# Router logits of three token tiles at a time, with the gate weights held in the array as three 32-column tiles

## The diff under test

The gate weights lie in the array (padded from 8 to 32 columns with zeros), and the tokens move through. Three tiles of tokens are worked in turn, each into its own 32 partitions of one PSUM bank, for each of the four feature blocks. ScalarE copies the 96x128 result to SBUF; one slot later TensorE turns it back, and ScalarE copies the 8 wanted columns of each tile to `glog`.

```diff
-        wg = sb("wg", [P, KT, EXPERTS], F32)
+        wg = sb("wg", [P, KT, LOG], F32)          # LOG = 32
+        lgT = sb("lgT", [TB * LOG, P], F32)       # TB = 3
-        def logits_at(u, i):
+        def logits_at(u, i, later=0):
             for p in range(PAIRS):
-                t = PRODUCTS * (u - FIRST_X2[p]) + i - 5
-                if 0 <= t < TILES:
-                    return p, t
+                g, off = divmod(PRODUCTS * (u - FIRST_X2[p]) + i - 7 - later, TB)
+                if off == 0 and 0 <= g < TILES // TB:
+                    return p, g
+        def logits_bank(g):
+            return TB * g + TB - 1
+            constant(nc.gpsimd.memset(wg[:, :, EXPERTS:LOG], 0.0))
-            sc.dma_start(wg[:, :, :], w_gate.rearrange("(k p) e -> p k e", p=P)).then_inc(small_in, 16)
+            sc.dma_start(wg[:, :, 0:EXPERTS], w_gate.rearrange("(k p) e -> p k e", p=P)).then_inc(small_in, 16)
...
                 if at:
-                    p, t = at
-                    n = TILES * p + t
-                    sc.wait_ge(logits_done, n + 1)
-                    nc.scalar.activation(glog[:, n, :], ps[:, t, 0:EXPERTS], ACT.Copy).then_inc(glog_ready, 1)
+                    p, g = at
+                    sc.wait_ge(logits_done, TILES // TB * p + g + 1)
+                    nc.scalar.activation(lgT[:, :], ps[0:TB * LOG, logits_bank(g), 0:P], ACT.Copy).then_inc(lgT_ready, 1)
+                at = logits_at(u, i, 1)
+                if at:
+                    p, g = at
+                    n = TILES * p + TB * g
+                    sc.wait_ge(logits_turned, TILES // TB * p + g + 1)
+                    turned = ps[:, logits_bank(g), P:P + TB * LOG].rearrange("p (t e) -> p t e", t=TB)
+                    nc.scalar.activation(glog[:, n:n + TB, :], turned[:, :, 0:EXPERTS], ACT.Copy)\
+                        .then_inc(glog_ready, 1)
...
-                    dve.wait_ge(glog_ready, GT)
+                    dve.wait_ge(glog_ready, GT // TB)
...
                     if n and u <= MLP_UNITS:
-                        pe.wait_ge(glog_ready, TILES * (n - 1) + t + 1)
+                        pe.wait_ge(x2_ready, TILES * (n - 1) + t + 1)
+                        if t % TB == TB - 1:
+                            pe.wait_ge(glog_ready, TILES // TB * (n - 1) + t // TB + 1)
...
-            def logits(p, t):
-                n = TILES * p + t
-                pe.wait_ge(x2_ready, n + 1)
+            def logits(p, g):
+                n = TILES * p + TB * g
+                pe.wait_ge(const_ready, 10)
+                pe.wait_ge(x2_ready, n + TB)
                 for kt in range(KT):
-                    last = nc.tensor.matmul(ps[:, t, 0:EXPERTS], x[:, kt, n * P:(n + 1) * P], wg[:, kt, :],
-                                            start=kt == 0, stop=kt == KT - 1)
+                    for j in range(TB):
+                        last = nc.tensor.matmul(ps[LOG * j:LOG * (j + 1), logits_bank(g), 0:P], wg[:, kt, :],
+                                                x[:, kt, (n + j) * P:(n + j + 1) * P],
+                                                start=kt == 0, stop=kt == KT - 1)
                 last.then_inc(logits_done, 1)
+            def turn_logits(p, g):
+                pe.wait_ge(lgT_ready, TILES // TB * p + g + 1)
+                nc.tensor.transpose(ps[:, logits_bank(g), P:P + TB * LOG], lgT[:, :], ident[0:TB * LOG, 0:TB * LOG])\
+                    .then_inc(logits_turned, 1)
...
                     if at:
                         logits(*at)
+                    at = logits_at(u, i, 1)
+                    if at:
+                        turn_logits(*at)
```

More of the change, by code:

```diff
@@ L26 @@
 ROUNDS = 8
+LOG = 32
 BLK = 384
@@ L200, in moe_program @@
         logits_done = sem("logits_done")
+        lgT_ready = sem("lgT_ready")
+        logits_turned = sem("logits_turned")
         glog_ready = sem("glog_ready")
```

## What the kernel has to compute

```python
def _moe2_ref(x, w_gate, w1, w2):          # x is x2 here: 2304 x 512; w_gate: 512 x 8
    logits = x @ w_gate
    logits = logits - logits.max()
    P = np.exp(logits)
    for _ in range(8):
        P /= P.sum(1, keepdims=True) + 1e-09
        P /= P.sum(0, keepdims=True) + 1e-09
        P *= N / E
    for e in range(E):
        out += P[:, e:e + 1] * (np.maximum(x @ w1[e], 0.0) @ w2[e])
```

## The kernel as it stood

| what | value |
|---|---|
| time, median of 3 runs | 1992.48 us (1991.93 to 1992.6) |
| the profiled execution: its time, its span | 1989.33 us, 1987.5 us |
| TensorE matmul busy (PE) | 1968.2 us, 99% |
| TensorE weight load busy (PEld) | 1770.3 us, 89% |
| VectorE (DVE), ScalarE (ACT), GpSimd (POOL) busy | 791.5, 810.7, 1161.7 us |
| mean DMA traffic | 74 GB/s |
| logits matmuls, L1101 | 144 records, first start 208.6 us, last 493.1 us |
| copies of the logits, L626 | 18, 178 ns each |

### Its profile

The page is one execution under the profiler, slowest core; times in us unless marked ns, Lnnn a source line. Parts: engine busy times, 40 slices in busy tenths (PEclk is TensorE's granted clock), DMA queues, the critical chain, the costliest instruction groups (busy, mean ns, idle before and its releaser), DMA issues.

```text
span 1987.5 us, 26236 instructions
## 1 busy us (share of the span) xinstructions
PE 1968.2 (99%) x10396; PEld 1770.3 (89%) x10396; DVE 791.5 (40%) x1379; ACT 810.7 (41%) x1400; POOL 1161.7 (58%) x867
## 2 busy tenths in 40 slices
PE   8999999999999999999999999999999999999999
PEld 7898999998888988888888889888889888888888
DVE  4655556554454332334423333233432333323333
ACT  5644444444433344334443333343443443333332
POOL 2766466464656655666655666655666556666553
PEclk9999999999999999999999999999999999999999
DMA  9422122122222222212232222222223222222221
GB/s 245 117 65 79 49 66 78 49 66 63 64 64 64 72 78 64 64 64 64 77 104 64 64 64 66 82 66 64 64 64 103 78 64 64 64 64 78 71 64 43
DMA packets 174985, 146.44 MB, mean 74 GB/s; under 512 B 9728, under 2 KB 141840, under 8 KB 174864
## 3 DMA queue, kind: packets, MB, share of 16 engines
q1 hardware_dynamic: 174144, 144.74, 24.8%
q10 hardware_dynamic: 720, 0.03, 0.0%
HBM read 140.01 MB, written 4.72 MB: 73 GB/s over the span
## 4 chain that ended last, share of the span: by engine, by line
PE 97%; DVE 1%; DMA 1%; ACT 0%; issue 0%; SPq 0%
PE ps L1087 17%; PE ps L1086 17%; PE ps L1085 16%; PE ps L1059 15%; PE ps L1057 15%; PE ps L1060 15%; DMA qkv<-in_v 1%; PE ps L965 1%; PE ps L1101 1%; PE ps L948 1%; PE ps L1093 0%; PE ps L979 0%; PE ps L933 0%; DVE acc L904 0%; SPq L351 0%
## 5 line engine op out<-in xcount | busy, mean ns | idle before, releaser
L452 POOL TENSOR_TENSOR w1l<-raw,w1h 128x768 fp32r<-128x768 f32 x120 | 223.2, 1860 | 740.7 <-PE ps L1060 740.0
L1087 PE MATMUL ps<-w2h,hh 128*128 128x512 f32 x1440 | 571.6, 397 | 0.0
L1086 PE MATMUL ps<-w2l,hh 128*128 128x512 f32 x1440 | 568.7, 395 | 0.0
L1057 PE MATMUL ps<-ring_parts,w1h 128*128 128x384 f32 x1680 | 563.2, 335 | 3.5 <-DVE hh L763 2.8
L1060 PE MATMUL ps<-ring_parts,w1l 128*128 128x384 f32 x1680 | 561.4, 334 | 0.0
L1085 PE MATMUL ps<-w2h,hh 128*128 128x512 f32 x1440 | 560.5, 389 | 0.0
L591 ACT ACTIVATE hh<-ps 128x384 fp32r<-128x384 f32 x240 | 118.4, 493 | 617.5 <-DVE ps L775 495.0
L1057 PEld LDWEIGHTS ps<-ring_parts,w1h 128*128 128x128 f32 x1680 | 315.6, 188 | 34.0 <-issue 3.8
L1059 PE MATMUL ps<-x_parts,w1h 128*128 128x384 f32 x960 | 322.8, 336 | 0.0
L1087 PEld LDWEIGHTS ps<-w2h,hh 128*128 128x128 f32 x1440 | 269.8, 187 | 57.3
L1060 PEld LDWEIGHTS ps<-ring_parts,w1l 128*128 128x128 f32 x1680 | 315.3, 188 | 0.0
(11 more groups left out here) (102 smaller groups left out, 1787.6 us busy)
## 6 DMA issues: line engine op xcount, KB each, us to landing
raw<-in_moe_w SPq DMA_DIRECT2D x384, 256.0 KB, 3.4
raw<-in_moe_w_in SPq DMA_DIRECT2D x48, 256.0 KB, 3.9
raw<-in_moe_w_out SPq DMA_DIRECT2D x48, 256.0 KB, 3.0
qkv<-in_q SPq DMA_DIRECT2D x16, 288.0 KB, 9.3
qkv<-in_k SPq DMA_DIRECT2D x16, 288.0 KB, 8.7
qkv<-in_v SPq DMA_DIRECT2D x16, 288.0 KB, 10.6
out<-acc SPq DMA_DIRECT2D x12, 192.0 KB, 2.5
out<-acc SPq DMA_DIRECT2D x12, 128.0 KB, 2.4
```

What stands on the lines that cost most here:

```text
L452: nc.gpsimd.tensor_tensor(w1l[:, u % 2, B22:T1, :].rearrange("p m c -> p (m c)"), r[:, KW:4 * KW], w1h[:, u % 2, B22:T1, :].rearrange("p m ...
L1057: nc.tensor.matmul(bank, wh, xh, start=i in (M1, M2, M5) and kt == 0, stop=False, skip_group_check=True)
L1086: nc.tensor.matmul(ps[:, t, :], hi, wl, start=False, stop=False)
L1087: last = nc.tensor.matmul(ps[:, t, :], lo, wh, start=False, stop=closes_sum(u) and i == 1)
```

## Forecast, written ahead of the run

TensorE, 97% of the chain of waits, was taken to bound the kernel. Six groups of 1.83 us (1.28 + 0.44 + 0.11), 11.0 us instead of 16.4, save 5.4 us: 1987.0 us, range 1984.3 to 1990.2.

## On the chip

Change in run time: -0.37%.

The changed kernel took 1984.29 us (median of 7 runs, 1981.93 to 1986.64), the kernel before 1991.93 us beside it (7 runs, 1988.56 to 1992.6). The ratio is 0.9963, 95% interval 0.9954 to 0.9972. By the medians that is 7.6 us less, and the interval reaches from 5.6 to 9.2 us.

The account below looks back on a forecast made before the run.

Parts of the forecast that it names:

- two terms of the sum: In a group of three tiles' logits on TensorE: passes at 1.28 us and both gaps at 0.44 us.
- TensorE sets the end: Where x2 is made, about 200 to 500 us: TensorE has no gap to speak of, 97% of the chain.
- The old logits cost 0.91 us a tile: Logits before the change: eight passes a tile, paced by 128-column weight loads; eighteen tiles cost 16.4 us.
- passes in three column tiles run at once: New logits on TensorE: passes in neighbouring column tiles overlap; full threefold overlap would save nearly 8 us.
- the kernel without any overlap: Rival for the new logits: 32-column passes don't overlap, 3.12 us a group, 2.3 us more in all; slower had chance 0.05.
- the degree of overlap: Passes of a new logits group: only neighbouring calls overlap, 12 x 0.107 = 1.28 us.
- The edges of a group: Gaps on TensorE before and after a logits group, where the column tile form changes: 0.44 us for both.
- The transpose that turns the result back: On TensorE, once for each group of three tiles' logits: 0.11 us.
- ScalarE's two new copies: Behind the next slot's work on ScalarE, where about 2 us stand open: should not hold TensorE.
- the forecast 1.83 us: One new logits group on TensorE: 1.28 us passes, 0.44 us gaps, 0.11 us turn back.

## Afterwards

### Why the prediction was right, and where its sizes were off

The prediction was 1987.0 us with a range of 1984.3 to 1990.2 us; measured were 1984.29 us, at the very edge of the range. That is 7.6 us below the 1991.93 us of the kernel before, where 5.4 us had been forecast. The direction and the mechanism were right; two terms of the sum were too large, and one loss was not foreseen.

TensorE works in units, one after the other, of seven products each. The logits lie in units 8 to 10, 16 to 18 and 24 to 26; after the change, in two groups of three token tiles in each of these stretches.

**TensorE sets the end, so what its program loses is the gain: right.** The chain of waits is 97% TensorE before and after. The three stretches with logits became 2.71, 2.68 and 2.18 us shorter, 7.57 us in sum, while the 92 units behind them took 1442.6 us in both kernels.

**The old logits cost 0.91 us a tile, set by the weight load and not by the 8 moving columns: right in size, the reason in part argued.** Unit 8, which only lost two tiles' logits, became 1.79 us shorter, 0.893 us a tile. With 32 instead of 8 columns moved through the same 128-column weights the kernel took 1990.18 us against 1991.05 us, no change that can be told, and passes still started every 112 ns. So it is not the moving columns; no run shortened the load alone.

**The main cause is that passes in three column tiles run at once: right.** A column tile is a 32-column strip of the array, with weights of its own. With all three token tiles in one column tile, and the same 24 passes and 32-column weights, a group's passes filled 2.73 us instead of 1.00 us and the kernel took 1995.44 us, slower than the 1991.05 us of the kernel before beside it. The prediction had put the kernel without any overlap at 1994.8 us. Lighter weights alone bring nothing here: the load is no longer the limit, but the 128 moving columns are, at 0.109 us a pass, as long as in a transpose that moves 128 columns.

**The size that missed most is the degree of overlap.** The prediction read twofold overlap from 24 passes of the kernel's attention stage, which use two column tiles, and then let the two passes of one float32 call hold up the next call, so that only neighbouring calls would overlap: 12 x 0.107 = 1.28 us. Measured were eight rounds of three passes, with starts at 0, 7, 13, then 133, 140, 147 ns and so on: 0.91 us from the first start to the end of the last round. The premise that passes begin strictly in program order did not hold. With the loops swapped, so that each token tile's eight passes stand together, the second tile still began beside the first one's fifth pass, ahead of three that stand before it; the passes of a group then filled 1.93 us and the kernel took 1988.78 us. With two column tiles both readings give the attention stage the same pace, so its total could not tell them apart. Its single starts could: in the trace of the kernel before, the first two of every 24 passes begin 6 or 7 ns apart, where passes of one column tile lie 58 ns apart. The first two were therefore those of two calls and not the two passes of one call.

The Trainium skill, "TensorE: Matmul & The Clock Gate", Part 3, states that matmuls start and end in program order, without reordering, and that weight loads are pulled ahead. Taken for the passes of float32 calls, the traces here do not agree, if the passes stand in the program as the loops write them: with the loops swapped, the second tile's passes begin at 467 ns, before three of the first tile's. The same section gives a measured 2.38-fold gain for three column tiles of 32 columns with 512 moving columns; here, with 128, the passes filled 1.00 us instead of 2.73 us, 2.7-fold, with the gap behind them in both.

**The edges of a group were also taken too large.** The gaps where TensorE changes from the full array to column tiles and back were put at 0.44 us a group, from the attention stage. Here TensorE stood 0.10 us ahead of a group (217.86 to 217.96 us) and 0.09 us behind it, and the next product's first matmul took 0.12 us more than its usual 0.17: 0.31 us. The Trainium skill, "TensorEngine Tiling (Array Packing)", Tiling Modes, says that a change of the tiling mode drains the engine; the gaps at both edges agree with that. The transpose that turns the result back cost what was forecast, 0.11 us, and ScalarE's two new copies held nothing up, as forecast: no wait of TensorE in the trace names them.

Together a group costs 1.33 us (0.91 + 0.31 + 0.11), and 1.32 us by the length of unit 9, which holds two, against the forecast 1.83 us. Six of them against eighteen tiles of 0.893 us would save 6 x (2.68 - 1.32) = 8.2 us.

**Some of it was given back, which the prediction did not see.** In unit 25 TensorE waits for VectorE to copy a tile's sum before it can turn that tile. That wait was there before, 0.7 us; it grew to 1.2 us, since TensorE arrives 1.77 us sooner by the logits missing from unit 24 and VectorE's copy only 1.25 us sooner. That the wait is what gave the 0.5 us back is read from the two traces; no run removed it.

The terms account for the distance between forecast and measurement. From the 5.4 us forecast, the overlap adds 6 x (1.28 - 0.91) = 2.2 us and the edges 6 x (0.44 - 0.31) = 0.8 us. The slightly smaller price of the old logits takes away 0.3 us and the longer wait 0.5 us. That makes 7.6 us. The kernel before measured 1991.93 us beside the change where the forecast had started from 1992.48 us, another 0.5 us. The misses of overlap and edges went the same way, and that the time still fell inside the range owes something to the two small losses.

### What to carry to other kernels

In this kernel a product with 8 output columns cost 112 ns a pass, with 8 columns moved or with 32. With the small operand held in the array as 32-column tiles and the large one moved through, the cost went over to the moving columns, and it was the simultaneous tiles, not the lighter load, that brought the gain. Put calls for different column tiles beside each other in the program: interleaved, the passes of three token tiles filled 1.00 us, one token tile after the other 1.93 us, and all in a single column tile 2.73 us. Before a pace is carried over from another stage, read the single starts there and not only the total: the first two, 7 ns apart, held the answer here. When time is taken off the bounding engine, look for the waits that it already has downstream, as they take part of the gain back.

### What the runs showed of the hardware

A float32 pass that moves 128 columns starts every 109 ns in one column tile, and three such passes in different column tiles start 7 ns apart. With the loops swapped, so that a column tile's eight passes stand together, TensorE reached about four passes ahead to fill a free column tile, and no further.

Eight moving columns and 32 cost the same in a float32 matmul with 128 weight columns, 112 ns a pass. Not everything with 128 weight columns costs that: with all token tiles in one column tile, the three transposes of 32 rows that turned the result back, moving 32 columns each, started 85 and 62 ns apart.

The records of the granted clock begin at 15.2 to 17.5 us, with 1.00 (2.4 GHz); in three of the five profiled executions it fell to 0.50 (1.2 GHz) for 3.4 us in the first 93 us of the program: twice in the changed kernel and in the one with a single column tile, once in the one with swapped loops, never in the kernel before and in the one with 32 moving columns. In the attention stage it fell 0.3 to 0.6 us behind a wait of TensorE of 1.4 us (changed kernel) and 1.5 us (single column tile). In unit 1 it fell 1.2 to 1.5 us behind a wait of 2.07 us, and the same wait stands in the two executions without a fall. The fall in unit 1 cost 1.57 us in the changed kernel. The kernel before has such runs too, since its mean granted clock was 0.998 in 6 of 25 runs, with times from 1992.92 to 1996.36 us; whether the change makes them more frequent can't be told from 7 runs. The stretches with logits are free of it.
